# Other order of the seven products of blocks 0 and 1 in the second layer's first matrix product

### What is the reference?

```python
def _attn_ref(q, k, v, cap):          # (2, 12, 448, 64) each
    scores = scale * np.matmul(q, k.transpose(0, 1, 3, 2))
    scores = cap * np.tanh(scores / cap)
    scores = scores - np.max(scores, axis=-1, keepdims=True)
    attn = np.exp(scores)
    attn = attn / (np.sum(attn, axis=-1, keepdims=True) + 1e-09)
    return np.matmul(attn, v)

def _moe_ref(x, w_in, w_out):         # (896, 768), (768, 2048), (2048, 768)
    h = x @ w_in
    g = np.where(h > 0.0, h, alpha * (np.exp(np.minimum(h, 0.0)) - 1.0))
    return g @ w_out

def _moe2_ref(x, w_in, w_out):
    h = x @ w_in
    g = np.maximum(0.01 * h, h)
    return g @ w_out

x = attn_out.transpose(0, 2, 1, 3).reshape(896, 768)
return _moe2_ref(_moe_ref(x, moe_w_in, moe_w_out), moe2_w_in, moe2_w_out)
```

### Which lines change?

The order of products was p1, p5, p6, p3, p7, p2, p4 in every block. Now a table `BLOCK_SEQ` gives it: block 0's p3, p7, p1, p5, p6, then block 1's p1, p5, p6, p3, p7, then block 0's p2 and p4 and block 1's p2 and p4, then blocks 2 to 7 as before. The orders of the other engines follow. Sums kept in SBUF (`block_u2`, `block_p1`) become two each, as two blocks are under way at once. VectorE makes block 1's four weight sums ahead of its loop; the parts of x for p2 and p4 come at other places; the differences for the second product (L795, L801) of columns 0 to 2 are made during block 3.

```diff
+BLOCK_SEQ = ([(0, p) for p in ("p3", "p7", "p1", "p5", "p6")] + [(1, p) for p in ORDER[:5]]
+             + [(i, p) for i in range(2) for p in ORDER[5:]] + [(i, p) for i in range(2, HF) for p in ORDER])
+BLOCK_AT = {product: q for q, product in enumerate(BLOCK_SEQ)}
+
+RESULTS = ([(0, "p3"), (0, "p7")] + [(i, p) for i, p in BLOCK_SEQ[5:] if p in ("p3", "p7", "p2", "p4")])
...
+SUM_ITEMS = ([n for n in range(GEMM1) if item_name(n)[1] in SUMS]
+             + [GEMM1 + BLOCK_AT[i, p] for i in range(HF) for p in SUMS]
+             + [n for n in range(GEMM2[1], ITEMS) if item_name(n)[1] in SUMS])
...
+        block_u2, block_p1 = (u2_even, u2_odd), (p1_even, p1_odd)
...
+            return RESULTS.index((i, p)) + 1
...
                 if i == 0:
 
                     act.wait_ge(xc_split, X_GROUPS.index("p5") + 1)
+                elif i == 1:
+
+                    act.wait_ge(x_sum_done, 4)
                 else:
-                    act.wait_ge(h_done, quarter_no(i - 1, "p2"))
-                nc.scalar.activation(block_p1, block_bank(i, "p1"), ACT.Copy).then_inc(block_p1_kept, 1)
+                    act.wait_ge(h_done, quarter_no(i - 2, "p2"))
+                nc.scalar.activation(block_p1[i % 2], block_bank(i, "p1"), ACT.Copy).then_inc(block_p1_kept, 1)
...
             w_high(GEMM1 + 4)
             w_high(GEMM1 + 5)
             x_high("p6")
+            x_high("p2")
             w_high(GEMM1 + 6)
-            for q in range(GEMM1, GEMM2[1]):
-                i, k = divmod(q - GEMM1, 7)
-                if k == 0 and i:
-                    leak(i - 1, "p4")
-                if k == 1:
+            w_high(GEMM1 + 7)
+            for q in range(GEMM1 + 1, GEMM2[1]):
+
+                i, p = BLOCK_SEQ[q - GEMM1 - 1]
+                if p == "p1" and i != 1:
                     block_keep(i)
-                if ORDER[k - 1] in ("p3", "p7", "p2"):
-                    leak(i, ORDER[k - 1])
+                if i == 0 and p == "p6":
+                    leak(0, "p3")
+                if i == 1 and p == "p1":
+                    leak(0, "p7")
+                if p in ("p2", "p4") or i and p in ("p3", "p7"):
+                    leak(i, p)
+                if i == 1 and p == "p5":
+                    x_high("p4")
+                    block_keep(1)
                 if q + 7 < GEMM2[1]:
...
             for p in SUMS:
-                weight_sum(GEMM1 + ORDER.index(p))
+                weight_sum(GEMM1 + BLOCK_AT[0, p])
             x_low("p1")
             dve.wait_ge(xc_split, X_GROUPS.index("p1") + 1)
             x_sum(y12, y12, y11, ALU.subtract)
...
             x_low("p6")
             dve.wait_ge(u3_done, HC)
             add_to(0, "p4", y21, kept_u2[0], y21_done)
-            for q in range(GEMM1, GEMM2[1] + 1):
-                i, k = divmod(q - GEMM1, 7)
-                if k == 0 and i:
-                    block_add(i - 1, "p4")
-                    block_hidden(i - 1, "p2")
-                    first_difference(1, i - 1)
-                    third_difference(1, i - 1)
-                if k == 1 and i:
-                    block_hidden(i - 1, "p4")
-                if k == 3:
+            for p in SUMS:
+                weight_sum(GEMM1 + BLOCK_AT[1, p])
+            for q in range(GEMM1 + 1, GEMM2[1] + 1):
+
+                i, p = BLOCK_SEQ[q - GEMM1 - 1]
+                if p == "p6":
                     block_add(i, "p6")
-                if k == 4:
-                    block_add(i, "p3")
-                if k == 5:
-                    block_add(i, "p7")
-                    block_hidden(i, "p3")
-                if k == 6:
-                    block_add(i, "p2")
-                    block_hidden(i, "p7")
-                if q + 8 < GEMM2[1] and q + 8 in SUM_ITEMS:
-                    weight_sum(q + 8)
-                if i == 0 and k == 2:
+                if i == 0 and p == "p6":
+                    block_add(0, "p3")
                     x_low("p2")
+                    block_hidden(0, "p3")
+                    block_add(0, "p7")
                     dve.wait_ge(xc_split, X_GROUPS.index("p2") + 1)
                     x_sum(y21, y21, y11, ALU.subtract)
-                if i == 0 and k == 4:
+                    block_hidden(0, "p7")
+                if i == 1 and p == "p5":
                     x_low("p4")
+                if i and p in ("p3", "p7") or p in ("p2", "p4"):
+                    block_add(i, p)
+                    k = quarter_no(i, p) - 2
+                    if p != "p3":
+                        block_hidden(*RESULTS[k])
+                if i >= 2 and p == "p1":
+                    block_hidden(i - 1, "p4")
+
+                if i == 3 and p in ("p1", "p5", "p3"):
+                    c = ("p1", "p5", "p3").index(p)
+                    first_difference(1, c)
+                    third_difference(1, c)
+                if i >= 3 and p == "p4":
+                    first_difference(1, i)
+                    third_difference(1, i)
+                if q + 8 < GEMM2[1] and q + 8 >= GEMM1 + 14 and q + 8 in SUM_ITEMS:
+                    weight_sum(q + 8)
...
+                k = BLOCK_AT[i, p] - 8
                 if k < 0:
-                    if p in ("p6", "p3", "p7"):
+                    if -6 <= k < -3:
                         pe.wait_ge(y11_done, HC)
-                    elif p in ("p2", "p4") or i == 1:
+                    elif k >= -3:
                         pe.wait_ge(y21_done, HC)
                     return
-                i, p = k // 7, ORDER[k % 7]
+                i, p = BLOCK_SEQ[k]
...
-            for i in range(HF):
-                for k in range(7):
-                    blocks(i, k)
+            for i, p in BLOCK_SEQ:
+                blocks(i, p)
```

More of the change, by code:

```diff
@@ L109, in item_name @@
     if n < GEMM2[1]:
-        return "blocks", ORDER[(n - GEMM1) % 7], (n - GEMM1) // 7
+        i, p = BLOCK_SEQ[n - GEMM1]
+        return "blocks", p, i
     return "second1", ORDER[(n - GEMM2[1]) // PQ], (n - GEMM2[1]) % PQ
 def raw_tables():
-    rows, reads, last = [], [], {}
+    rows, reads, last, first = [], [], {}, {}
     for n in range(ITEMS):
@@ L122, in raw_tables @@
         elif stage == "blocks":
-            if p == "p1":
+            if j not in first:
+                first[j] = len(rows)
                 rows += [LAYER_UNITS + j, LAYER_UNITS + j + HF]
-                r0 = len(rows) - 2
+            r0 = first[j]
             reads.append({"p5": [r0 + 1], "p7": [r0, r0 + 1], "p4": [r0 + 1]}.get(p, [r0]))
@@ L141 @@
 LO_ON_POOL = [n for n in range(ITEMS) if n not in LO_ON_DVE]
-SUM_ITEMS = [n for n in range(ITEMS) if item_name(n)[1] in SUMS]
+SUM_ITEMS = ([n for n in range(GEMM1) if item_name(n)[1] in SUMS]
+             + [GEMM1 + BLOCK_AT[i, p] for i in range(HF) for p in SUMS]
+             + [n for n in range(GEMM2[1], ITEMS) if item_name(n)[1] in SUMS])
 X_GROUPS = ("p3", "p7", "p1", "p5", "p6", "p2", "p4")
@@ L201, in build @@
         later.close()
-        block_u2, block_u4, block_p1 = (rows(n, 1, blocks_place)[:, 0, :] for n in ("block_u2", "block_u4", "block_p1"))
-        rows("y11_p3_p7", 5 * HC, blocks_place)
+        u2_even, block_u4, p1_even, u2_odd, p1_odd = (rows(n, 1, blocks_place)[:, 0, :] for n in (
+            "u2_even", "block_u4", "p1_even", "u2_odd", "p1_odd"))
+        block_u2, block_p1 = (u2_even, u2_odd), (p1_even, p1_odd)
+        rows("y11_p3_p7", 5 * HC - 2, blocks_place)
         p6_hi, p1_hi, p5_hi, p5_lo, p6_lo, p1_lo = (rows(n, HC, blocks_place, F32R) for n in (
@@ L267, in block_bank @@
         def block_bank(i, p):
-            return bank(block_ring[(7 * i + ORDER.index(p)) % 8])
+            return bank(block_ring[BLOCK_AT[i, p] % 8])
         def unit_hidden(u):
@@ L385, in g_source @@
             c, t = 2 * j + 2, HF * l + 2 * j + 2
-            quarter = {"p3": 2, "p1": 3, "p2": 4}
+            quarter = {"p3": "p7", "p1": "p2", "p2": "p4"}
             table = {"p1": (b11, (g_done, c)), "p5": (t1_of[l], (t1_done, t)), "p6": (b11, (t2_done, PQ * l + j + 1)),
@@ L391, in g_source @@
             if l and p in quarter:
-                there = quarter_done, 4 * (c - 1) + quarter[p]
+                there = quarter_done, quarter_no(c - 1, quarter[p])
             return rows_of[:, 2 * j:2 * j + 2, :], there
         def quarter_no(i, p):
-            return 4 * i + ("p3", "p7", "p2", "p4").index(p) + 1
+            return RESULTS.index((i, p)) + 1
         def product_no(i, p):
-            return FIRST_UNITS + 7 * i + ORDER.index(p) + 1
+            return FIRST_UNITS + BLOCK_AT[i, p] + 1
         def product_end(l, p):
@@ L710, in _ @@
             x_high("p6")
+            x_high("p2")
             w_high(GEMM1 + 6)
-            for q in range(GEMM1, GEMM2[1]):
-                i, k = divmod(q - GEMM1, 7)
-                if k == 0 and i:
-                    leak(i - 1, "p4")
-                if k == 1:
-                    block_keep(i)
-                if ORDER[k - 1] in ("p3", "p7", "p2"):
```

(78 more changed lines are left out.)

### What did one profiled run look like?

One profiled execution on the slowest core, in us unless ns is written; L12 is line 12 of the kernel. 1 busy time (PEld: TensorE's weight loads), 2 busy tenths in 40 slices (PEclk: granted clock), 3 DMA queues, 4 the chain that ended last, 5 costly groups with the idle time before them and its releaser, 6 DMA issues. The chain is left out here.

```text
span 597.4 us, 8605 instructions
## 1 busy us (share of the span) xinstructions
PE 567.0 (95%) x2908; PEld 505.0 (85%) x2908; DVE 467.6 (78%) x707; ACT 354.5 (59%) x606; POOL 281.3 (47%) x297
## 2 busy tenths in 40 slices
PE   6898989899999999999999999769999999999997
PEld 5676679788998999999999999669999998899997
DVE  5788888867776223898989898878888868999881
ACT  6998978989995445644644463344444445554440
POOL 6779998899986656551000004645556530000000
PEclk9999989999999999999999999879999999999999
DMA  5365543465332333335645330111111234546241
GB/s 169 101 173 135 106 100 101 152 146 137 90 84 70 88 115 114 116 105 181 191 132 180 111 106 27 54 54 54 53 54 54 78 108 150 167 133 211 81 154 58
DMA packets 34172, 67.07 MB, mean 112 GB/s; under 512 B 6864, under 2 KB 18768, under 8 KB 34128
## 3 DMA queue, kind: packets, MB, share of 16 engines
q1 hardware_dynamic: 33984, 66.28, 37.8%
q10 hardware_dynamic: 144, 0.23, 0.1%
HBM read 63.70 MB, written 2.80 MB: 111 GB/s over the span
## 5 line engine op out<-in xcount | busy, mean ns | idle before, releaser
L550 POOL TENSOR_TENSOR w_lo<-w_raw,w_hi 128x768 fp32r<-128x768 f32 (+1 forms) x62 | 101.9, 1644 | 153.2 <-ACT w_hi L614 153.0
L614 ACT ACTIVATE w_hi<-s_sum 128x768 fp32r<-128x768 f32 (+1 forms) x64 | 43.9, 685 | 75.3 <-DVE s_sum L858 44.2
L614 ACT ACTIVATE w_hi<-w_raw 128x768 fp32r<-128x768 f32 (+1 forms) x77 | 56.5, 736 | 33.7 <-PE o_ps L1091 16.0
L594 ACT ACTIVATE soft<-soft,neg_max 112x448 f32<-112x448 f32 x96 | 63.1, 662 | 2.1 <-DVE soft L741 2.1
L741 DVE TENSOR_SCALAR_CACHE_REDUCE soft<-soft,neg_abs 112x448 f32<-112x448 f32 x96 | 60.5, 668 | 1.9 <-ACT soft L584 1.6
L748 DVE TENSOR_TENSOR p_lo<-probs_t,p_hi 112x896 fp32r<-112x896 f32 x37 | 40.3, 1089 | 22.3 <-ACT p_hi L603 22.0
L550 POOL TENSOR_TENSOR w_lo<-s_sum,w_hi 128x384 fp32r<-128x384 f32 x32 | 38.4, 1217 | 32.6 <-ACT w_hi L614 32.5
L1089 PE MATMUL mlp_ps<-x_hi,w_hi 128*128 128x448 f32 x132 | 49.6, 376 | 0.0
L1091 PE MATMUL mlp_ps<-x_hi,w_lo 128*128 128x448 f32 x132 | 48.6, 368 | 0.0
L1090 PE MATMUL mlp_ps<-x_lo,w_hi 128*128 128x448 f32 x132 | 48.6, 368 | 0.0
L584 ACT ACTIVATE soft<-scores 112x896 f32<-112x896 f32 x47 | 43.0, 914 | 7.0 <-PE scores L1052 7.0
(11 more groups left out here) (230 smaller groups left out, 1750.6 us busy)
## 6 DMA issues: line engine op xcount, KB each, us to landing
w_raw<-w_units SPq DMA_DIRECT2D x120, 384.0 KB, 3.2
q_raw<-qT SPq DMA_DIRECT2D x24, 224.0 KB, 2.9
k_raw<-kT SPq DMA_DIRECT2D x23, 224.0 KB, 2.7
v_raw<-v_rows SPq DMA_DIRECT2D x24, 112.0 KB, 2.9
inv_all<-inv_rows SPq DMA_DIRECT2D x24, 112.0 KB, 3.2
y_t<-y_out SPq DMA_DIRECT2D x12, 224.0 KB, 2.8
inv_rows<-row_inv SPq DMA_DIRECT2D x24, 1.8 KB, 2.8
k_raw<-kT ACTq DMA_DIRECT2D x1, 224.0 KB, 3.2
```

What stands on the lines that cost most here:

```text
L550: pool.tensor_tensor(w_part(w_lo, n), w_source(n), f32(w_part(w_hi, n)), ALU.subtract).then_inc(w_lo_pool, 1)
L594: nc.scalar.activation(soft[0:QT, b, t, :], soft[0:QT, b, t, :], ACT.Exp, bias=neg_max[:, c, t:t + 1], scale=-1.0, accum_out=row_sum[:, h ...
L614: nc.scalar.activation(w_part(w_hi, n), w_source(n), ACT.Copy).then_inc(w_hi_done, 1)
```

### How fast was the old version?

| | us |
|---|---|
| time, median of 3 runs | 595.75 (593.57 to 597.27) |
| profiled execution, its own time | 599.19 |
| its span in the trace | 597.4 |
| TensorE matmul busy | 567.0 (95%) |
| VectorE busy | 467.6 (78%) |
| ScalarE busy | 354.5 (59%) |
| GpSimd busy | 281.3 (47%) |

### Did it help?

Faster: a run takes 1.6% less time than it did.

| | before | after |
|---|---|---|
| time, median of 4 runs each, us | 596.51 (593.57 to 597.91) | 586.87 (585.67 to 588.14) |
| ratio after / before | | 0.984, 95% interval 0.981 to 0.987 |
| profiled execution, its own time, us | 599.19 | 588.14 |
| its span, us | 597.4 | 586.4 |
| blocks 0 and 1 in the trace, us | 39.34 | 29.21 |

The kernel is faster by 1.6% (9.6 us). "Blocks 0 and 1" is the time from the start of block 0's first product to that of block 2's first.

What follows compares the result with a forecast made beforehand. TensorE was taken to bound the kernel, standing twice in block 0 for x from VectorE. 12.7 us of waits and low clock, less 4.4 of new gaps and 1 of low clock, gave 7.3 won: 588.5 us, range 583.5 to 593.5.

Steps and rivals of the forecast that it cites:

- p6 as the fifth product finds its x ready: Block 0, p3 and p7 first: p6 due at 378.5, its x ready at 378.2, so the 3.17 us wait closes.
- p4 as the twelfth product has its x in time: Block 0's p4, due 11 products after 371.13, at 391.5 plus the new gaps, was to find its x ready.
- The two old waits with their low clock are 12.7 us, all to be won: Block 0: 3.17 us before p6, 5.90 before p4, plus low clock of 1.4 and 2.2 us behind them; together 12.7 us.
- The low clock is a part of the loss: TensorE behind block 0's waits: clock 0.51 for 5.3 us loses about 2.2 us behind the longer, estimated 1.4 behind the shorter.
- New waits of 4.4 us, and about 1 us of low clock behind them: TensorE: 2.2 us before the ninth product, 1.5 before the tenth, 0.7 before block 1's p5; low clock 0.5 to 1.5.
- four weight sums at 0.8 us each: VectorE makes block 1's four sums, about 0.8 us each from 379.7, before taking block 0's results.
- the first of the two bank waits: Ninth product, due at 386.7, waits for p3's bank, which VectorE frees at 388.7; put at 2.2 us.
- The new waits are VectorE's order: VectorE does block 1's sums, p2's low part and p4's sum before freeing p3's and p7's banks: gaps 2.2 and 1.5 us.
- Everything later keeps its pace: Work after the changed stage was to run as before, adding nothing to the 7.3 us won.
- The time ends on the other side if the short waits keep the clock at half: Slower case: clock half from 382 to 397 us, VectorE's long operations 4 us longer, about 598 us; slower given 0.05.

### Why was the prediction right?

The forecast was 588.5 us (583.5 to 593.5) and faster by over 1%; the kernel took 586.87 against 596.51.

The main cause of the gain is that, with other products put in front of it, block 0's p4 no longer stands where TensorE has to wait for its x. With p2 and p4 moved alone the kernel took 588.6 us against 596.8, 8.2 us of it; with p3 and p7 moved alone it took 596.4, nothing. The x of p4 itself was not ready sooner: 22.65 us after the first product of block 0, and 21.95 before. With p4 twelfth instead of seventh, TensorE reaches it 23.7 us after the first.

One other way was not tried: to have x for p4 sooner. Before, the sum for it was ready at 387.10, but ScalarE took it up at 390.18 only, as its order puts the activation of p3 in front, and that waits for VectorE's add (timelines of VectorE and ScalarE, before):

```profile
384.85 2.25 DVE L877 TENSOR_TENSOR u_first<-u_first,y 128x1344 f32<-128x1344 f32 x1
...
389.33 0.54 ACT L662 ACTIVATE act_g<-scores 128x448 f32<-128x448 f32 x1 [6.00 <-DVE scores L923]
...
390.18 1.31 ACT L645 ACTIVATE p_hi<-u_first 128x1344 fp32r<-128x1344 f32 x1
```

Those 3.1 us lie in the order of the engines' work and not in its length; what another order of ScalarE alone would have won, no run shows.

Point by point:

- *p6 as the fifth product finds its x ready.* Right. By the trace before it was due at 378.5 with x at 378.2. After, it started 7.30 us after block 0's first product, without a wait, 0.26 us after VectorE's record of x had ended. On that clock the forecast was 7.4. The margin was thin, about 0.1 us: before, the product had begun 0.15 us after that record's end.
- *p4 as the twelfth product has its x in time.* Right, by 1.1 us (22.65 against 23.7), and with the help of the new waits: they hold TensorE back by 2.9 us. Where two of them were taken away, TensorE stood 1.80 us for p4's x again.
- *The two old waits with their low clock are 12.7 us, all to be won.* Right as a sum when both go, too simple as a list. The wait before p6 (3.17 us, and an estimated 1.4 of low clock) was worth nothing by itself: when it alone was taken away, the waits behind it grew to 2.78 and 7.58 us, and p4 began 21.7 us after the first product instead of 22.1. VectorE and ScalarE make x for p4 in a chain that hardly asks for TensorE: before, the last matmuls of p6 and p3 had begun at 381.4 and 383.2, and VectorE came to add the two up at 387.0 and 388.7. So TensorE reached p4 sooner and stood longer. Not all of it is that: the low part for p4 took 2.36 us in that trace instead of 1.56, and without these 0.8 us p4 would have begun sooner by an estimated 1.2 us and not by 0.4. Only once p4 is out of the way does that first wait count, and then for 1.4 us in the traces (stage 30.57 against 29.21), as three short waits take its place.
- *The low clock is a part of the loss.* Right. Before, the granted clock was 0.51 for 5.3 us behind the wait for p4, which is the lower level, 1.2 GHz; the estimate was 2.2 us. With that wait filled by useless matmuls the clock stayed at 1.00 and the kernel before took 593.1 us instead of 596.8 (ratio 0.992 to 0.998); the stage was 2.6 us shorter, of which about 0.2 is another thing, the quicker pace told of in the last section. The Trainium skill, "TensorE: Matmul & The Clock Gate", section "What's actually happening", says that a gate halves the array's clock according to how busy it has been of late; the trace agrees, with 0.51 behind the wait of 5.90 us and 1.00 with the same stretch filled.
- *New waits of 4.4 us, and about 1 us of low clock behind them.* This is the term that was mis-sized. Their places and causes came as said: block 1's p5 for its weights, the ninth and tenth products for banks that VectorE frees late. Their sizes were 0.85, 0.91 and 1.16 us, 2.92 in all, and behind them the granted clock stayed at 1.00. The prediction reckoned four weight sums at 0.8 us each, from one that had taken 0.73 with GpSimd at work for a part of it. After the change they ran at 0.56 each, with GpSimd idle but for the last 0.5 us, and all four took 2.4 us. VectorE had p3 added up 14.2 us after block 0's first product, where the prediction had 15.5. The low part for p2 took 2.06 instead of the 1.56 reckoned, which ate up some of it. A slip is in the sum as well: the first of the two bank waits was put at 2.2 us, but its own times (388.7 less 386.7) give 2.0.
- *The new waits are VectorE's order.* Right as to the banks, but there is nothing behind it: with both banks freed before the long x operations, their waits went, 1.80 us came before p4, and the kernel took 586.1 us, the same. The chain of VectorE and ScalarE up to p4's x is the limit that is left in this stage. It is not all work: in both kernels VectorE stands 1.22 us before it adds up p6, for ScalarE's copy of p1, whose product TensorE had long ended (trace after; what another place for that copy is worth was not tried by itself).

```profile
384.74 0.62 DVE L940 TENSOR_TENSOR u_even<-p_even,scores 128x448 f32<-128x448 f32 x1 [1.22 <-ACT p_even L671]
```

- *Everything later keeps its pace.* Not so in the profiles: blocks 2 to 7 took 78.13 us before and 76.63 after. That 1.5 us was in no term, and the last section shows that the order of products does not set it; it may have helped the time, by luck.
- *The time ends on the other side if the short waits keep the clock at half.* That did not happen: the granted clock was 1.00 over the whole stage.

Taken together: 12.7 less 4.4 less 1 gave 7.3 us; 12.7 less 2.9 gives 9.8, and with the 0.3 us of quicker pace in the stage that is the 10.1 us by which blocks 0 and 1 got shorter in the trace.

### What carries over to other kernels?

When an engine waits twice in a row for the same producer, look at whether the producer's chain hangs on the engine at all: if not, taking away the first wait feeds the second, as here, where the first one (3.17 us) alone was worth nothing. Where an operand arrives late, put independent products in front of the one that needs it, and count which buffers they hold until when. A wait of several us on TensorE costs more than its length when the granted clock falls behind it; read that from a window right behind the wait.

### What did the runs show of the hardware?

Beside the two levels of the clock there are two paces at a granted clock of 1.00. Blocks 2 to 7, the same 378 matmuls in each kernel, took 78.13 us in the profile before and 76.63 in that after; in the four other kernels they took 76.63 (only p2 and p4 moved), 78.12 (only p3 and p7 moved), 76.61 (useless matmuls in the waits) and 78.11 (the changed kernel with VectorE freeing both banks first). Here are the windows of before, of the changed kernel, and of the last of these:

```profile
410.47:488.60 78.13, 78.13 (x380) 70.96 (x379) 65.67 (x97) 35.52 (x69) 42.95 (x39) 1.00 0.24 71
```

```profile
401.77:478.40 76.63, 76.63 (x380) 71.11 (x379) 69.96 (x105) 37.86 (x75) 47.28 (x42) 1.00 0.24 73
```

```profile
399.49:477.60 78.11, 78.11 (x379) 70.96 (x378) 70.68 (x107) 38.69 (x77) 47.58 (x43) 1.00 0.24 71
```

78.13 / 378 is 0.2067 us for a matmul, 76.63 / 378 is 0.2027. It does not follow the fall of the clock: of the kernels with low clock ahead of these blocks two had the long pace and one the short, of those without it one had the long pace and two the short. The pace changes within a run: in the profile before, the products ahead of the wait for p6 ran at 0.2027 and those from 381.59 to the end of block 7 at 0.2067, wherever the clock was full. What sets it stays open. It is 1.5 us of the 11.0 us between the two profiled spans, and a likely reason, not shown, for part of the scatter of the times (593.4 to 599.7 us for the kernel before). Another is the clock in the rest of the kernel: of the ten runs with useless matmuls, the five with a mean granted clock of 0.999 or 1.000 took 591.6 to 593.0 us, the five with 0.993 to 0.997 took 593.3 to 598.1. That is why the stage, and not the span, was used for the sum.

The clock also did not fall behind every wait. Behind 2.78 us without matmuls, in the kernel with only p3 and p7 moved, the granted clock of the next product was 1.00 (first row), while behind 7.58 us it was 0.50 (second row); behind 3.17 us, before the change, it was 0.55 (fence behind).

```profile
384.33:386.20 1.87, 1.87 (x9) 1.58 (x9) 1.87 (x1) 0.38 (x1) 1.87 (x2) 1.00 0.18 13
393.96:399.20 5.24, 5.24 (x14) 4.68 (x15) 4.11 (x8) 2.34 (x5) 1.00 (x1) 0.50 0.18 59
```

```profile
378.35:381.59 3.24, 3.24 (x9) 2.94 (x10) 2.97 (x6) 0.94 (x2) 2.19 (x3) 0.55 0.52 154
```

VectorE's operations on two inputs in SBUF have no fixed length here. The third weight sum of block 1 took 1.25 us before the change, with GpSimd at work from 381.08 (timeline of VectorE, then of GpSimd, before), and 0.56 after the change, at 382.49, with GpSimd idle until 383.05.

```profile
381.27 1.25 DVE L858 TENSOR_TENSOR s_sum<-w_raw,s_sum 128x384 f32<-128x384 f32 x1
```

```profile
381.08 4.60 POOL L550 TENSOR_TENSOR w_lo<-s_sum,w_hi 128x384 fp32r<-128x384 f32 x3 [1.05 <-ACT w_hi L614]
```

The Trainium skill, "GPSIMD Engine Reference", section "1. Specifications", says that GpSimd shares its SBUF interfaces with VectorE and gets in the way of VectorE's instructions with two SBUF inputs. The trace agrees, with 1.25 us against 0.56.

Not every overlap lengthens VectorE's operation. Before, the low part for p5 began 0.46 us ahead of a GpSimd subtraction and took 1.56 us, no longer than with GpSimd idle; the subtraction took 1.97, where one by itself at 390.36 took 1.00.

```profile
371.41 1.56 DVE L873 TENSOR_TENSOR p_lo<-y,p_hi 128x1344 fp32r<-128x1344 f32 x1 [1.40 <-ACT p_hi L645]
```

```profile
371.87 1.97 POOL L550 TENSOR_TENSOR w_lo<-s_sum,w_hi 128x384 fp32r<-128x384 f32 x1 [4.86 <-ACT w_hi L614]
...
390.36 1.00 POOL L550 TENSOR_TENSOR w_lo<-s_sum,w_hi 128x384 fp32r<-128x384 f32 x1 [4.68 <-ACT w_hi L614]
```
